# Zero keys, a second load queue, doubled tables, a regrouped passage and a multiplied table of ones

## What was changed

- Two blocks of zeros are put ahead of the keys, written by VectorE, and the first tile reads them in place of keys before the sequence, so its scores are made by 16 matmuls of 192 columns a group as in the other tiles, not by 48 of 64 columns.
- The keys of the first two tiles are loaded by ScalarE's queue; the other loads stay with SyncE.
- Only one head of each table is loaded. The others are made by doubling, 1, 2 and 4 heads at a time, GpSimd all but the first two doublings of the first kind, which ScalarE does.
- `cst` is loaded in two parts, the second one later.
- In the woven steps GpSimd makes the low part of the weights of blocks 4 to 9; VectorE makes its last maximum after its last copy into `xt_all`, and TensorE waits for that copy after the first six second products, not before them.
- TensorE multiplies a table of ones 20 times before the first scores, into a bank that is written over later.

```diff
@@ -34,6 +34,7 @@
 HQ = P // 2
...
 QUADS = 4
+BLOCKS = P // HQ
 SIDE = (0, 1, 1, 0)
...
 PERIOD = 2 * S // P
@@ -52,6 +53,7 @@
 SEEN = ((1, (0, 1)), (2, (0, 1)), (0, (0,)), (3, (1,)))
...
 LAG = 2
+WARM = 20
 def constants():
@@ -63,13 +65,12 @@
     cst[:, o:o + TPC * E] = np.tile(E - np.arange(E), TPC)
...
-    base = np.empty((P, KINDS, 2, KW), np.float32)
+    base = np.empty((P, KINDS, KW), np.float32)
     for kind, t in enumerate((PERIOD, SEAM + 1, 1, SEAM)):
...
         seen = (q >= k) & (q - k < WIN) & (k >= q // S * S)
-        base[:, kind, 0] = np.where(seen, -4.0 * (q - k), MASKED)
-        base[:, kind, 1] = base[:, kind, 0] / 2.0
+        base[:, kind] = np.where(seen, -4.0 * (q - k), MASKED)
     thr = np.broadcast_to(CAP * np.arange(NCAP), (E, NCAP))
...
     ee = np.broadcast_to(np.arange(E), (NPLAN, E))
@@ -168,7 +169,7 @@
...
         A_KEEP = A_W + 8 * CHUNK
-        k_sb, _, place = at("k_sb", [P, N // HQ, KD, HQ], F32, A_KEEP)
+        k_sb, _, place = at("k_sb", [P, BLOCKS + N // HQ, KD, HQ], F32, A_KEEP)
         bias_late, _, place = at("bias_late", [P, 2, H, KW], F32, place)
...
         shifted_v, _, place = at("shifted_v", [P, VR, DM], F32, place)
@@ -186,10 +187,10 @@
...
-        def bias(t, h):
+        def bias(t, lo, hi):
             kind = kind_of(t)
-            return bias_late[:, kind % 2, h, :] if kind > 1 else (bias_start, bias_after)[kind][:, 0, h, :]
+            return bias_late[:, kind % 2, lo:hi, :] if kind > 1 else (bias_start, bias_after)[kind][:, 0, lo:hi, :]
...
         place = top[0]
@@ -244,7 +245,7 @@
         LOGITS = TURNED[0][:, 0:TPC * (E + 1)]
...
-        names = """eps_set first_upper dve_passed pool_passed cst_in rest_in const_done empties
+        names = """ones_set no_keys bias_act cst_rest eps_set first_upper dve_passed pool_passed cst_in rest_in const_done empties
             qk_in0 qk_in1 qk_in2 qk_in3 qk_in4 qk_in5 qk_in6 qk_in7 qk_first v_in0 v_in1 v_in2 v_in3 u_in0 u_in1 u_in2 u_in3 base_first base_rest base_seam bias_done
...
             win_in0 win_in1 win_in2 win_in3 wout_in0 wout_in1 wout_in2 wout_in3 w_hi w_hi_early w_lo_early w_lo xt_split_h xt_split_l
@@ -273,14 +274,13 @@
-        BLOCKS = P // HQ
         def stage(i, lag):
...
-        BIAS_AFTER = {2: (SEAM, 2, 4), 3: (SEAM, 4, 6), 4: (SEAM, 6, 8), 5: (SEAM + 1, 2, 4), 6: (SEAM + 1, 4, 6), 7: (SEAM + 1, 6, 8)}
-        BIAS_AT = {0: 0, 1: H - 2, SEAM: 2 * (H - 2), SEAM + 1: 3 * (H - 2)}
+        DOUBLES = (1, 2, 4)
+        BIAS_AFTER = {2 + len(DOUBLES) * i + n: (SEAM + i, n) for i in range(2) for n in range(len(DOUBLES))}
+        BIAS_AT = {0: -2, 1: 1, SEAM: 4, SEAM + 1: 7}
...
         QUARTERS = ((0, "in"), (0, "out"), (1, "in"), (1, "out"))
@@ -291,6 +291,7 @@
         WOVEN = {f: range(4 + 2 * f, 6 + 2 * f) for f in range(BEGUN)}
...
         EARLY_BLOCKS = len(EARLY) // 2
+        POOL_BLOCKS = WOVEN[BEGUN - 1][0]
...
@@ -301,18 +302,22 @@
             eng.wait_ge(s["any_done"], 1)
...
+        def load_queries(eng, t, lo, hi, sem):
+            eng.dma_start(q_sb[:, t, lo:hi, :], q_d[:, t, lo:hi, :]).then_inc(s[sem], 16)
+        def load_keys(eng, t, lo, hi, sem):
+            b = BLOCKS * t
+            eng.dma_start(k_sb[:, BLOCKS + b:2 * BLOCKS + b, lo:hi, :], k_d[:, b:b + BLOCKS, lo:hi, :]).then_inc(s[sem], 16)
         @block.sync
...
-            def load_scored(t, lo, hi, sem):
-                sp.dma_start(q_sb[:, t, lo:hi, :], q_d[:, t, lo:hi, :]).then_inc(s[sem], 16)
-                b = slice(BLOCKS * t, BLOCKS * t + BLOCKS)
-                sp.dma_start(k_sb[:, b, lo:hi, :], k_d[:, b, lo:hi, :]).then_inc(s[sem], 16)
             def load_tile(t):
-                load_scored(t, 0, KD, f"qk_in{t % QK}")
+                load_queries(sp, t, 0, KD, f"qk_in{t % QK}")
+                load_keys(sp, t, 0, KD, f"qk_in{t % QK}")
...
@@ -350,12 +355,12 @@
                 sp.wait_ge(s["gated"], r + 1)
...
-            load_scored(0, 0, PAIRS, "qk_first")
-            sp.dma_start(bias_start[:, 0, 0:2, :], base_d[:, 0, :, :]).then_inc(s["base_first"], 16)
-            load_scored(0, PAIRS, KD, "qk_in0")
-            load_tile(1)
-            sp.dma_start(bias_late[:, 0, 0:2, :], base_d[:, 2, :, :]).then_inc(s["base_rest"], 16)
-            sp.dma_start(cst[:, :], cst_d).then_inc(s["cst_in"], 16)
+            load_queries(sp, 0, 0, PAIRS, "qk_first")
+            sp.dma_start(bias_start[:, 0, 0, :], base_d[:, 0, :]).then_inc(s["base_first"], 16)
+            load_queries(sp, 0, PAIRS, KD, "qk_in0")
+            sp.dma_start(bias_late[:, 0, 0, :], base_d[:, 2, :]).then_inc(s["base_rest"], 16)
+            load_queries(sp, 1, 0, KD, "qk_in1")
+            sp.dma_start(cst[:, 0:P], cst_d[:, 0:P]).then_inc(s["cst_in"], 16)
             load_tile(2)
...
             load_shifted(0)
@@ -363,13 +368,14 @@
             load_tile(3)
...
             load_shifted(2)
-            sp.dma_start(bias_late[:, 1, 0:2, :], base_d[:, 3, :, :]).then_inc(s["base_seam"], 16)
-            sp.dma_start(bias_after[:, 0, 0:2, :], base_d[:, 1, :, :]).then_inc(s["base_seam"], 16)
+            sp.dma_start(bias_late[:, 1, 0, :], base_d[:, 3, :]).then_inc(s["base_seam"], 16)
+            sp.dma_start(bias_after[:, 0, 0, :], base_d[:, 1, :]).then_inc(s["base_seam"], 16)
             load_tile(4)
...
             load_tile(5)
+            sp.dma_start(cst[:, P:], cst_d[:, P:]).then_inc(s["cst_rest"], 16)
             sp.dma_start(wgs[:, :, :], w_gs.rearrange("(t p) e -> p t e", p=P)).then_inc(s["rest_in"], 16)
...
@@ -439,10 +445,12 @@
             pool.wait_ge(s["empties"], 1)
...
-            def slopes(t, lo, hi):
-                for h in range(lo, hi):
-                    nc.gpsimd.tensor_scalar(bias(t, h), bias(t, h % 2), 2.0 ** (h % 2 - h), 1.0, ALU.mult, ALU.mult).then_inc(s["bias_done"], 1)
+            def slopes(t, n):
+                h = DOUBLES[n]
+                if n > 0:
+                    pool.wait_ge(s["bias_done"], BIAS_AT[t] + n)
+                nc.gpsimd.tensor_scalar(bias(t, h, 2 * h), bias(t, 0, h), 2.0 ** -h, 1.0, ALU.mult, ALU.mult).then_inc(s["bias_done"], 1)
...
@@ -451,15 +459,19 @@
                     p = probs_of(g, h)
...
-            pool.wait_ge(s["base_first"], 16)
-            slopes(0, 2, H)
+            pool.wait_ge(s["bias_act"], 2)
+            nc.gpsimd.tensor_scalar(bias(0, HG, H), bias(0, 0, HG), 2.0 ** -HG, 1.0, ALU.mult, ALU.mult).then_inc(s["bias_done"], 1)
             pool.wait_ge(s["base_rest"], 16)
-            slopes(1, 2, H)
+            for n in range(len(DOUBLES)):
+                slopes(1, n)
             def early_split(b, lower):
...
                 if lower:
-                    pool.wait_ge(s["w_hi_early"], b + 1)
+                    if b < EARLY_BLOCKS:
+                        pool.wait_ge(s["w_hi_early"], b + 1)
+                    else:
+                        pool.wait_ge(s["w_hi"], b + 1 - EARLY_BLOCKS)
                     nc.gpsimd.tensor_tensor(lo, raw, hi.bitcast(F32), ALU.subtract).then_inc(s["w_lo_early"], 1)
...
                     if b == 0:
@@ -509,6 +521,9 @@
...
                 g_lower(0, f)
+                for b in WOVEN.get(f, ()):
+                    if b < POOL_BLOCKS:
+                        early_split(b, True)
             with pool.Fori(1, NCH) as c:
...
                     g_lower(c, f)
@@ -657,6 +672,14 @@
                     split_upper(c + 1, 0)
...
+            load_keys(act, 0, 0, PAIRS, "qk_first")
+            load_keys(act, 0, PAIRS, KD, "qk_in0")
+            load_keys(act, 1, 0, KD, "qk_in1")
+            act.wait_ge(s["base_first"], 16)
+            for n in range(2):
+                h = DOUBLES[n]
+                after(act, s["bias_act"], n)
+                nc.scalar.activation(bias(0, h, 2 * h), bias(0, 0, h), ACT.Copy, scale=2.0 ** -h).then_inc(s["bias_act"], 1)
             for i in range(NG):
...
                     act.wait_ge(s["list_written"], 16)
@@ -665,8 +688,10 @@
                 square(0, f)
...
                     turned_out(NG - T_BACK + f)
+                if f == BEGUN - 1:
+                    w_upper(WOVEN[f][0])
                 g_upper(0, f)
-                for b in WOVEN[f]:
+                for b in WOVEN[f][f == BEGUN - 1:]:
                     w_upper(b)
...
             dense(0, None, True, BEGUN)
@@ -728,8 +753,9 @@
                 ins.then_inc(s[sem], 1)
...
+            nc.vector.memset(k_sb[:, 0:BLOCKS, :, :], 0.0).then_inc(s["no_keys"], 1)
             nc.vector.memset(counts[:, :], 0.0)
-            nc.vector.memset(ones[:, :], 1.0)
+            nc.vector.memset(ones[:, :], 1.0).then_inc(s["ones_set"], 1)
             nc.vector.memset(sums[:, :, :, 1:2], 1e-9).then_inc(s["eps_set"], 1)
...
                 raw, hi, lo = (w[:, b % 4, :] for w in weights(*SPLITS[b // 4]))
@@ -752,11 +778,15 @@
                     dve.wait_ge(s["base_rest"], 16)
...
                     dve.wait_ge(s["base_seam"], 32)
-                if t in BIAS_AT and hh > 1:
```

(36 more changed lines are left out.)

## What the kernel has to compute

```python
def _attn_ref(q, k, v):                      # B, H, S, D = 4, 8, 576, 64; window = 128
    scores = scale * np.matmul(q, k.transpose(0, 1, 3, 2))
    rel = pos[:, None] - pos[None, :]
    slopes = 2.0 ** (-8.0 * (np.arange(H, dtype=np.float32) + 1) / H)
    bias = slopes[:, None, None] * (-np.abs(rel).astype(np.float32))[None, :, :]
    mask = (rel >= 0) & (rel < window)
    scores = np.where(mask, scores + bias[None], -1000000000.0)
    scores = scores - np.max(scores, axis=-1, keepdims=True)
    attn = np.exp(scores)
    attn = attn / (np.sum(attn, axis=-1, keepdims=True) + 1e-09)
    return np.matmul(attn, v).astype(np.float32)

def _moe_ref(x, w_in, w_out):                # 2304 tokens, 512 -> 2048 -> 512
    h = x @ w_in
    g = np.where(h >= 1, h, np.where(h <= -1, 0.0, (h + 1) ** 2 / 4.0))
    return (g @ w_out).astype(np.float32)

def _moe2_ref(x, w_skip, w_gate, w1, w2):    # routed experts; out = x where no token scores over 0
    do_compute = (x @ w_skip) > 0
    out = x.copy()
    if not do_compute.any():
        return out.astype(np.float32)
    ...

def reference(**kwargs):
    ...
    attn_out = _attn_ref(**attn_kwargs)
    x = np.ascontiguousarray(attn_out.transpose(0, 2, 1, 3)).reshape(B * S, H * D)
    x = _moe_ref(x=x, **moe_kwargs)
    return _moe2_ref(x=x, **moe2_kwargs)
```

## Baseline

| | |
|---|---|
| time, median of 3 runs | 513.91 us (511.16 to 514.22) |
| the profiled execution | 510.72 us, span 509.0 us |
| granted TensorE clock | 0.998 |
| PE busy | 492.9 us (97%) |
| DVE busy | 356.7 us (70%) |
| ACT busy | 215.2 us (42%) |
| POOL busy | 216.8 us (43%) |

### Its profile

One profiled execution on the slowest core, in us unless ns is written; L12 is line 12 of the kernel. 1 busy time (PEld: TensorE's weight loads), 2 busy tenths in 40 slices (PEclk: granted clock), 3 DMA queues, 4 the chain that ended last, 5 costly groups with the idle time before them and its releaser, 6 DMA issues.

```text
span 509.0 us, 11657 instructions
## 1 busy us (share of the span) xinstructions
PE 492.9 (97%) x4073; PEld 435.2 (86%) x4073; DVE 356.7 (70%) x1046; ACT 215.2 (42%) x578; POOL 216.8 (43%) x300
## 2 busy tenths in 40 slices
PE   5899999989999999999999999999999999999995
PEld 4677777979898999989999899998899998999993
DVE  3899999766643688745888448885478864588842
ACT  4989999636533322224222342223422233322222
POOL 5889998513322233325333243333433332433333
PEclk9999999999999999999999999999999999999999
DMA  8788998165000300021000210002010002100021
GB/s 267 233 267 289 289 300 255 44 230 224 3 0 1 124 1 1 1 63 62 0 0 0 62 62 0 0 0 62 0 62 0 0 6 56 62 2 1 1 63 65
DMA packets 22285, 40.18 MB, mean 79 GB/s; under 512 B 3024, under 2 KB 4432, under 8 KB 22240
## 3 DMA queue, kind: packets, MB, share of 16 engines
q1 hardware_dynamic: 21728, 39.51, 24.1%
q0 software_dynamic: 512, 0.08, 0.1%
HBM read 30.85 MB, written 8.74 MB: 78 GB/s over the span
## 4 chain that ended last, share of the span: by engine, by line
PE 90%; POOL 3%; DVE 2%; SPq 2%; DMA 1%; issue 1%; ACT 0%; DVEq 0%
PE bank L1086 13%; PE bank L1088 13%; PE bank L1191 13%; PE bank L1192 13%; PE bank L1190 13%; PE bank L1087 13%; PE both L1145 4%; PE bank L1119 4%; PE bank L1107 3%; POOL probs L452 2%; DMA bias_after<-in_base 1%; DVE wout_l L737 1%; SPq L311 0%; SPq L309 0%; POOL bias_late L445 0%
## 5 line engine op out<-in xcount | busy, mean ns | idle before, releaser
L498 POOL TENSOR_TENSOR g_hl<-g_tmp,g_hl 128x384 fp32r<-128x384 f32 x96 | 119.7, 1247 | 268.6 <-ACT g_hl L640 254.4
L634 ACT ACTIVATE g_tmp<-g_tmp 128x384 f32<-128x384 f32 x96 | 50.4, 524 | 211.3 <-DVE g_tmp L903 211.3
L1086 PE MATMUL bank<-xt_h,win_h 128*128 128x384 f32 x384 | 130.1, 339 | 0.3 <-DVE win_l L737 0.3
L1088 PE MATMUL bank<-xt_h,win_l 128*128 128x384 f32 x384 | 129.5, 337 | 0.0
L1087 PE MATMUL bank<-xt_l,win_h 128*128 128x384 f32 x384 | 129.0, 336 | 0.0
L1190 PE MATMUL bank<-wout_h,g_hl 128*128 128x512 f32 x288 | 112.7, 391 | 1.6 <-DVE xt_all L784 1.6
L1192 PE MATMUL bank<-wout_h,g_hl 128*128 128x512 f32 x288 | 113.7, 395 | 0.0
L1191 PE MATMUL bank<-wout_l,g_hl 128*128 128x512 f32 x288 | 113.5, 394 | 0.0
L903 DVE TENSOR_SCALAR g_tmp<-bank 128x384 f32<-128x384 f32 x96 | 52.9, 551 | 69.1 <-PE bank L1088 64.9
L814 DVE CUSTOM_DVE_ANT_0 both<-x_rows_sb,gates 128x512 f32<-128x512 f32 x90 | 96.6, 1114 | 0.0
L908 DVE TENSOR_TENSOR g_tmp<-bank,g_tmp 128x384 f32<-128x384 f32 x96 | 53.5, 558 | 51.3 <-ACT g_tmp L634 51.2
(11 more groups left out here) (80 smaller groups left out, 500.7 us busy)
## 6 DMA issues: line engine op xcount, KB each, us to landing
shifted_v<-in_v SPq DMA_DIRECT2D x19, 256.0 KB, 3.5
v_sb<-in_v SPq DMA_DIRECT2D x18, 256.0 KB, 4.0
q_sb<-in_q SPq DMA_DIRECT2D x17, 256.0 KB, 4.2
k_sb<-in_k SPq DMA_DIRECT2D x17, 256.0 KB, 5.0
x_rows<-x_rows_sb SPq DMA_DIRECT2D x5, 769.5 KB, 5.7
out<-x_rows_sb SPq DMA_DIRECT2D x5, 768.0 KB, 3.6
gates<-in_gs_rows SPq DMA_DIRECT2D x3, 768.0 KB, 12.6
win_raw<-in_w_in SPq DMA_DIRECT2D x8, 256.0 KB, 5.2
```

The costliest lines, as they stand in the source:

```text
L498: nc.gpsimd.tensor_tensor(g_hl[:, f % 4, 1, :], g_tmp[:, f % 2, :], g_hl[:, f % 4, 0, :].bitcast(F32), ALU.subtract).then_inc(s["g_lo"], 1)
L1086: pe.matmul(dst, ah, bh, start=(i == 0), stop=False)
L1088: last = pe.matmul(dst, al, bh, start=False, stop=end)
```

## Measured

Change in run time: -0.61%.

The changed kernel took 508.69 us in the median of 8 runs (506.92 to 511.58), the kernel before 512.75 us in 8 runs on the same chip (511.16 to 514.22). The two medians are 4.1 us apart, 0.8%. The ratio of times that goes with the interval is a separate estimate, 0.9939 (0.9918 to 0.9960), or 0.6%, about 3.1 us; both say faster, and the gain is known to about 1 us. The profiled execution took 507.43 us, its span is 505.7 us (509.0 us before, 3.3 us less).

The account below looks back on a forecast made before the run. The prediction took TensorE, with work in 97% of the span, to bound the kernel. It summed 513.9 us less 3.4 for the begin and 1.4 for the passage to 509.1 us, range 506.5 to 512.3.

Parts of the forecast that it names:

- TensorE sets the end, and time can be won only at the begin and in the passage: Whole kernel: TensorE has work in 97% of the span; gains only where it idles or issues more than needed.
- The passage gives 1.4 us of TensorE's 1.64 us: Into the dense layer: six splits on GpSimd and the wait behind six products take away 1.4 us of TensorE's wait.
- The begin gives 3.4 us of a possible 4.5 us: Start of the kernel: earlier first shift and sooner, cheaper tables together save 3.4 us of a possible 4.5.
- The first shift at 4.7 us, 2 us sooner: Begin: VectorE's first shift, at 6.68 us before, comes at about 4.7 us, 2 us earlier.
- The second queue brings the loads sooner: Begin: keys on a second queue help the first shift; two queues and halved tables bring seam tables perhaps 2.5 us sooner.
- A lead passes GpSimd, with the seam tables 2.5 us sooner and the table work halved: Begin, GpSimd: seam tables perhaps 2.5 us sooner; six longer instructions replace twelve of 0.34 us, perhaps 1 us less.
- Multiplying ones costs nothing, it fits ahead of the keys: Begin, TensorE: multiplying ones before the first keys land, at 3.65 us in the kernel before, costs nothing.
- The strongest way to the other side, GpSimd too slow for the splits: Passage: slow GpSimd splits cost some 2 us a step over four steps, 8 us against 4.8 won, ending at 517 us.

Follow-up runs that it names:

- The passage alone: Kernel before with only six splits moved to GpSimd, VectorE's last maximum behind its last copy, TensorE's wait behind six second products: 509.04 us, ratio 0.9940.
- the begin alone: Changed kernel with the old passage into the dense layer put back, its new begin kept: 510.95 us, ratio 0.9983 to the kernel before.

## Afterwards

### Why the time came out as predicted, by other parts than predicted

The main cause of the measured gain is the passage from attention into the dense layer, not the begin. The passage alone took the kernel from 512.05 us to 509.04 us, 3.0 us and a ratio of 0.994 (0.9914 to 0.9965); the begin alone took it to 510.95 us, 1.1 us and a ratio of 0.998 (0.9959 to 1.0007), not clear of nothing. Together they make the 4.1 us between the medians of the whole change; by the ratio of the whole change, 0.9939, the begin gave less still.

The passage gave its time in two places. The first is the one that the edit is about. Before, TensorE stood 1.64 us for VectorE's last copy into the attention's output ahead of its first second product. In the changed kernel this idle time is gone, and the stretch from VectorE's first to its fifth clip of the dense layer is 18.68 us where it was 20.39 us: 1.71 us. With the order of the last maximum and of TensorE's wait changed alone it was 19.20 us (1.19 us of it), with six splits moved to GpSimd alone 20.06 us (0.33 us). The second place is the end of the program: from the last clip to the end are 11.8 us where there were 12.8 to 12.9 us, 1.0 to 1.1 us less, though no work there was changed. It hangs on VectorE's program being six instructions shorter. With six idle instructions put back on VectorE (one execution) the end took 12.8 us again and the 18.68 us stayed; with six added on GpSimd instead, in the kernel before, it took 12.8 us. What comes sooner is the landing of GpSimd's last write of the experts' lists, which it waits for before it ends: 2.6 to 2.7 us after its issue in the six traces with the short end, 3.5 to 3.8 us in the five with the long one.

Point by point:

- **TensorE sets the end, and time can be won only at the begin and in the passage: right in the main, but for the 1.0 us at the end of the program.** From the fifth clip at 111 us on, every kernel ran in step with the one before to within 0.1 us, up to the last clip.
- **The passage gives 1.4 us of TensorE's 1.64 us: right in mechanism, a little low.** It measured 1.71 us. The 1.0 us at the end was not foreseen and could not be read from the rows of the passage.
- **The begin gives 3.4 us of a possible 4.5 us: the step that failed.** Three times too much: 1.1 us in the medians, with an interval of 2.1 us less to 0.4 us more that shuts out 3.4 us, and 1.2 to 1.7 us of lead at the twelfth group in the two traces with the whole new begin. Of the 3.4 us, 2 were for the first shift, which came 0.78 us sooner; the 1.4 us that are left were for the tables, and from the first to the twelfth group the lead grew by 0.7 and 0.5 us in the two traces. The steps of it:
  - *The first shift at 4.7 us, 2 us sooner.* It came at 5.90 us, 0.78 us sooner, for the most part because 16 matmuls took 1.56 us and not the 0.88 us that I had read from a later row; 0.34 us more went to the ones. I took the price of a matmul from a stretch in which it costs about half. It is the price at half the granted clock: in the kernel with the order of the passage alone changed, the same 16 took 1.56 us at 14.84 us, where the granted clock reads 0.50, and 0.83 us at 18.51 us, where it reads 1.00.
  - *The second queue brings the loads sooner.* The second group's queries landed at 7.2 us, 5.37 us after their issue, with the keys of the next tile beside them on the other queue (6.5 to 6.8 us in three more traces of this kind). With those keys behind, they landed at 6.1 us, and the third group then waited for the keys until 8.77 us. The second queue changed which transfer came first. This is what the Trainium skill says in "DMA: Bandwidth & Descriptors", section "Issuing engines are not separate DMA queues": transfers share the same engines whoever starts them, and only issue time is saved. The traces agree: the transfer engines were busy for 0.99 of the stretch from 3 to 7 us.
  - *A lead passes GpSimd, with the seam tables 2.5 us sooner and the table work halved.* This held: they landed 2.5 us sooner (15.1 us for 17.6 us), GpSimd's 1.71 us wait for them went, and it was through the tables 2 us sooner. But I had read over in the diff where another wait went: the constants came in two parts, and VectorE copied the second one at the ninth group, 24.19 us, when its load had just landed (before, it had waited 1.16 us for this copy at 9.04 us). TensorE lost 0.78 us there. With this copy moved to the 21st group the lead at the fourth group's output was 1.53 us and not 0.12 us. In the time that is not shown: 508.11 us, ratio 0.9914, can't be told apart from the changed kernel, and at the twelfth group the lead was 0.30 us.
- **Multiplying ones costs nothing, it fits ahead of the keys: not so.** The ones ran until 4.09 us and put the first scores off by 0.34 us, from 3.67 us to 4.01 us. In return the slow rows ended between 10 and 11 us in three traces with them and near 15 us in the one without, though with the keys of tile 1 loaded later they lasted beyond 13 us in spite of the ones. In the medians this was not to be told from nothing (508.69 us with them, 509.34 us without).
- **The strongest way to the other side, GpSimd too slow for the splits: did not happen.** Two splits took it 2.53 us, against VectorE's 2.10 us, and it was ready 0.29 us before the next step's work.

The two misses nearly cancelled: 2.3 us too much from the begin, and 1.6 us too little from the passage (1.4 us forecast, 3.0 us measured). Of 4.8 us forecast 4.1 us came, and the time itself was met to 0.4 us (508.69 us for 509.1 us) because the kernel before, too, took 512.75 us in these runs and not 513.91 us. That is luck, not reading.

### What to carry to other kernels

A price read from a steady stretch of TensorE does not hold at the begin; take it from a row of the same stretch, or count both. A wait that the change moves (here a copy of late constants, now in the middle of a full pipeline) is looked for in the diff with the same care as those it takes away. A lead at the begin is not yet a gain in time: here it moved by up to 3 us from one trace to the next before the dense layer, with the same code. When a change moves instructions from one engine to another, split the trace at marks that both kernels share: here about a quarter of the gain came at the far end of the program, where no instruction was changed, and pads of idle instructions were what showed it.

### What the runs showed of the hardware that was not expected

- The granted clock reads 1.00 throughout the first 20 us of the changed kernel, and yet the same 16 score matmuls took 1.56 us at 4 us and 0.88 us at 13 us, one of them 524 ns and 323 ns, and a weight load 225 ns and 133 ns. That the slow rows are those of the 1.2 GHz level shows in another trace, of the kernel with the order of the passage alone changed. There the granted clock fell from 1.00 to 0.50 (of 2.4 GHz) between 14 and 15 us, after pauses of 0.38 us and 1.36 us of TensorE, and came back to 1.00 between 17 and 18 us. The same 16 matmuls took 1.56 us in between, again 524 ns each, with weight loads of 225 ns:

```profile
13.84 1.06 PE L1122 MATMUL bank<-cst,probs 128*128 128x128 f32 x6 [1.36 <-POOL probs L452]
14.84 1.56 PE L1110 MATMUL bank<-k_sb,q_sb 64*64 64x192 f32 x16
18.51 0.83 PE L1110 MATMUL bank<-k_sb,q_sb 64*64 64x192 f32 x16
```

That trace was 0.94 us behind the kernel before ahead of these slow rows (13.84 us for 12.90 us) and 1.83 us behind at the first copy, after them. Before the rows became fast at the begin, TensorE had worked from 3.65 us on with one pause of 0.27 us in the kernel before (fast from about 8.9 us), had multiplied ones and scores from 1.77 us with a pause of 1.65 us in the changed kernel (fast from about 10.8 us), and without the ones had worked from 3.67 us with pauses of 1.42 us and less (fast near 15 us). So with half of TensorE's work at the begin gone, the slow rows lasted longer; that the missing work is the reason is argued. The Trainium skill, "TensorE: Matmul & The Clock Gate", section "What's actually happening", says that the throttled state is the default and activity releases it; the slow first rows of all eleven traces agree with that, and the clock column of the profile does not show them.
- TensorE stood without any wait in the middle of a group, 0.88 us in the changed kernel, 0.5 to 1.9 us at a time in eight others, at places that differ from one to the next, while the loads kept the transfer engines near full:

```profile
57.67 0.32 PE L1135 MATMUL bank<-k_sb,q_sb 64*64 64x192 f32 x1 [0.88 <-issue]
```

The transfers of the changed kernel from 54.8 to 57.7 us (queue, kind: packets, MB, share of 16 engines) have one of instructions among them:

```profile
q1 hardware_dynamic: 442, 0.80, 85.7%
q8 instruction: 1, 0.02, 3.2%
```

That TensorE waited there for its own instructions behind those loads is argued, not shown. It is one reason why a single trace can't tell 1 us at the begin: at the first clip of the dense layer the five other kernels with the old begin were 0.19 to 3.08 us behind the kernel before.
- The length of VectorE's program set where the whole program ends, by 1.0 us, 12.8 to 12.9 us or 11.8 us after the last clip in eleven traces, with nothing between. It did so through GpSimd's last write of the experts' lists, which landed 3.5 to 3.8 us or 2.6 to 2.7 us after its issue. The five traces with the late landing count 19 transfers of instructions on queue 14, the six others 18; the one more is in flight at 504.6 us in the kernel before, 1.3 us ahead of the landing, and nothing of its kind stands at the same place of the changed kernel. That this transfer holds the write back is argued, not shown. The Trainium skill, "Runtime: NRT & Kernel Launch", section "Instruction fetch mechanics", says that a taken branch to a place outside what is already fetched forces a fetch before execution goes on. A branch over the experts stands in this stretch, but GpSimd comes to it only behind the late landing, so that such a fetch does not account for the difference here.
